# Reordering the attention pipeline of a fused attention, soft MoE and tanh-FFN kernel into cycles of one query tile

**Profile.** How to read it: one execution, slowest core, us unless ns; L and a number is a source line. 1 busy time by engine, 2 the same in 40 slices (tenths; PEclk the granted TensorE clock), 3 DMA queues, 4 the chain that set the end, 5 groups by cost and what they waited for, 6 DMA issues and landing times.

```text
span 456.4 us, 9725 instructions
## 1 busy us (share of the span) xinstructions
PE 443.9 (97%) x3491; PEld 356.4 (78%) x3491; DVE 341.9 (75%) x780; ACT 353.0 (77%) x677; POOL 162.2 (36%) x230
## 2 busy tenths in 40 slices
PE   8999999999999999999999999889999999999996
PEld 7788888898888888988988534355788888888885
DVE  4777677767867776777776576379999899979991
ACT  7787888878878888788776154188999999999961
POOL 4242551633515525245000010025455455535530
PEclk9999999999999999999999999989999999999999
DMA  8228329175283471842954999930000200020002
GB/s 310 74 56 307 101 46 348 38 231 182 47 316 83 120 274 40 278 141 48 394 226 162 378 422 421 419 157 0 2 0 1 93 1 2 0 93 0 1 1 92
DMA packets 23743, 67.37 MB, mean 148 GB/s; under 512 B 2704, under 2 KB 11792, under 8 KB 18576
## 3 DMA queue, kind: packets, MB, share of 16 engines
q1 hardware_dynamic: 23472, 66.60, 41.1%
q10 hardware_dynamic: 224, 0.16, 0.1%
HBM read 58.09 MB, written 3.15 MB: 134 GB/s over the span
## 4 chain that ended last, share of the span: by engine, by line
PE 91%; DMA 4%; DVE 2%; ACT 1%; issue 1%; SPq 0%; POOL 0%; DVEq 0%; ACTq 0%; POOLq 0%
PE b L1010 15%; PE b L995 14%; PE b L1200 10%; PE b L1201 10%; PE b L1202 10%; PE b L982 9%; PE b L983 7%; DMA ring_b<-in_w 4%; PE b L1118 3%; PE b L965 3%; PE b L1187 2%; PE b L1028 2%; PE b L1052 1%; PE b L1032 1%; PE b L1226 1%
## 5 line engine op out<-in xcount | busy, mean ns | idle before, releaser
L753 DVE TENSOR_REDUCE st<-b 128x1 f32<-128x768 f32 x96 | 91.4, 952 | 57.9 <-PE b L983 57.9
L465 POOL TENSOR_TENSOR uu<-uu,sq 128x256 f32<-128x256 f32 x94 | 70.8, 776 | 103.2 <-ACT uu L602 103.2
L508 ACT ACTIVATE probs<-b,st 128x768 f32<-128x768 f32 x96 | 95.0, 989 | 11.1 <-DVE st L756 7.9
L519 ACT ACTIVATE pt<-b 128x512 f32<-128x512 f32 x96 | 56.9, 592 | 36.2 <-PE b L995 36.2
L995 PE MATMUL b<-const,probs 128*128 128x128 f32 x576 | 78.8, 273 | 0.0
L1200 PE MATMUL b<-woh,gh 128*128 128x512 f32 x192 | 76.0, 396 | 0.0
L1201 PE MATMUL b<-wol,gh 128*128 128x512 f32 x192 | 75.2, 392 | 0.0
L982 PE MATMUL b<-kt,qt 96*128 96x384 f32 x192 | 74.1, 386 | 0.8 <-ACT probs L508 0.5
L995 PEld LDWEIGHTS b<-const,probs 128*128 128x128 f32 x576 | 66.6, 141 | 5.5 <-DVE pt L765 0.3
L426 POOL TENSOR_TENSOR kt<-raw,kt 64x256 fp32r<-64x256 f32 x48 | 33.8, 728 | 99.2 <-ACT kt L478 99.2
L983 PE MATMUL b<-kt,qt 128*128 128x384 f32 x192 | 65.3, 340 | 0.0
(11 more groups left out here) (132 smaller groups left out, 780.1 us busy)
## 6 DMA issues: line engine op xcount, KB each, us to landing
ring<-in_w SPq DMA_DIRECT2D x16, 1024.0 KB, 9.2
ring_b<-in_w SPq DMA_DIRECT2D x9, 1024.0 KB, 8.1
raw<-in_k SPq DMA_DIRECT2D x16, 384.0 KB, 4.3
raw<-in_q SPq DMA_DIRECT2D x16, 384.0 KB, 4.3
ring_n<-in_w SPq DMA_DIRECT2D x4, 1024.0 KB, 11.4
wo_raw<-in_w_out SPq DMA_DIRECT2D x4, 1024.0 KB, 9.6
win<-in_w_in SPq DMA_DIRECT2D x4, 1024.0 KB, 12.1
ring_x<-in_w SPq DMA_DIRECT2D x3, 1024.0 KB, 9.7
```

What stands on the lines that cost most here:

```text
L465: ins = pool.tensor_tensor(uu[:, r, cols], uu[:, r, cols], sq[:, r, cols], ALU.mult)
L508: act.activation(probs[:, h].rearrange("p (a n) -> p a n", a=2), score[h][:, :].rearrange("p (a n) -> p a n", a=2)[:, :, 0:HALF], ACT.Exp, ...
L519: act.activation(pt[:, n % 2, h, 0:PT_A], turned(u)[:, 0:PT_A], ACT.Copy).then_inc(pt_a, 1)
L753: dve.tensor_reduce(neg, score[h][:, :].rearrange("p (a n) -> p a n", a=2)[:, :, 0:HALF], AX.XY, ALU.max, negate=True).then_inc(max_done, 1)
```

**Starting point.**

- median of 3 runs: 458.38 us (458.24 to 458.42)
- profiled execution, span: 456.4 us
- TensorE matmul busy: 443.9 us (97%)
- ScalarE busy: 353.0 us (77%)
- VectorE busy: 341.9 us (75%)
- GpSimd busy: 162.2 us (36%)

**Task.**

```python
# batch 2, heads 8, seq 768, head_dim 64, proj (64, 6)
q_bits = (q @ proj > 0); k_bits = (k @ proj > 0)      # 6 bits: the bucket of a row
mask = bucket(q_bits)[:, :, :, None] == bucket(k_bits)[:, :, None, :]
scores = where(mask, q @ k.T / sqrt(64), -1e9)
attn = exp(scores - max(scores)); attn /= sum(attn) + 1e-9
x = (attn @ v) as (1536, 512)
# soft MoE: 8 experts of 4 slots, widths 512 -> 1024 -> 512
logits = x @ phi; d = softmax over tokens; c = softmax over slots
x = c @ experts(d.T @ x)
# FFN 512 -> 2048 -> 512
h = x @ w_in; out = (h - tanh(h)) @ w_out
```

**Modification.** The steps of one unit become cycles of one query tile of both heads, on TensorE, ScalarE and VectorE. In cycle c TensorE does: scores of unit 2c-1 and of unit 2c, transposes of unit 2c-2, bucket bits if due, the product with V of tile c-2, the output of tile c-3, transposes of unit 2c-1. ScalarE does: copy of transposes 2c-2, exponentials 2c-1 and 2c, copy of output c-2, copy of transposes 2c-1, one preparation. VectorE: row maxima 2c-1 and 2c, copy 2c-2, bits, kept output c-3, denominators c-1, copy 2c-1.

```diff
@@ -241,12 +241,16 @@
             p, r = divmod(u, UNITS)
             return p, r % 2, r // 2
 
-        def bits_step(w):
-
-            p, r = divmod(w, UNITS)
-            if r in (3, 7) and p + 1 < PAIRS:
-                return p + 1, (r - 3) // 4
+        def bits_in(c):
+
+            p, r = divmod(c, TILES)
+            if r in (2, 4) and p + 1 < PAIRS:
+                return p + 1, r // 2 - 1
             return None
+
+        def is_unit(u):
+            return 0 <= u < UNIT_ALL
+
 
         STEPS = CHUNKS * FT
 
@@ -488,13 +492,11 @@
                 act.wait_ge(bits_done, 2 * pair + h + 1)
                 act.activation(raw[0:D, 0, h], raw[0:D, 0, h], ACT.Copy, scale=SCALE).then_inc(q_scaled[h], 1)
 
-            def prepare(w):
-
-                p, r = divmod(w, UNITS)
-                for h in range(2):
-                    for n, what in enumerate((high_k, high_q, scale_q)):
-                        if p + 1 < PAIRS and r == 2 + 4 * h + n:
-                            what(p + 1, h)
+            def prepare(c):
+
+                p, r = divmod(c, TILES)
+                if p + 1 < PAIRS:
+                    (high_k, high_q, scale_q)[r % 3](p + 1, r // 3)
 
             def exp_unit(u):
                 _, h, _ = unit(u)
@@ -520,6 +522,8 @@
 
             def copy_ot(n):
                 act.wait_ge(pv_done, n + 1)
+                if n and n % LT == 0:
+                    act.wait_ge(x_written, n)
                 act.activation(xt[:, n % LT], ox[:, 0:P], ACT.Copy).then_inc(ot_copied, 1)
 
             def first_copy_qa(h):
@@ -540,14 +544,17 @@
                 high_q(0, h)
                 first_copy_qa(h)
                 first_query_masks(h)
-            for w in range(UNIT_ALL + 4):
-                if w < UNIT_ALL:
-                    exp_unit(w)
-                if w % 2 == 0 and w >= 4:
-                    copy_ot((w - 4) // 2)
-                if 1 <= w <= UNIT_ALL:
-                    copy_pt(w - 1)
-                prepare(w)
+            for c in range(OUT_ALL + 2):
+                if is_unit(2 * c - 2):
+                    copy_pt(2 * c - 2)
+                for u in (2 * c - 1, 2 * c):
+                    if is_unit(u):
+                        exp_unit(u)
+                if c >= 2:
+                    copy_ot(c - 2)
+                if is_unit(2 * c - 1):
+                    copy_pt(2 * c - 1)
+                prepare(c)
 
 
             for n, (t0, t1) in enumerate(((0, 4), (4, TOK))):
@@ -764,18 +771,21 @@
                 dve.wait_ge(pt_written, 2 * u + 2)
                 dve.tensor_copy(pt[:, n % 2, h, PT_A:S], turned(u)[:, PT_A:S]).then_inc(pt_b, 1)
 
-            def step(w):
-                if w % 2 and w >= 5:
-                    keep_output((w - 5) // 2)
-                if w + 1 < UNIT_ALL:
-                    row_max(w + 1)
-                if 1 <= w <= UNIT_ALL:
-                    copy_pt(w - 1)
-                if w % 2 and bits_step(w):
-                    stage_bits(*bits_step(w))
-                if w % 2 == 0 and 2 <= w <= UNIT_ALL:
-                    denominators((w - 2) // 2)
-                    inverses((w - 2) // 2)
+            def cycle(c):
+                for u in (2 * c - 1, 2 * c):
+                    if is_unit(u):
+                        row_max(u)
+                if is_unit(2 * c - 2):
+                    copy_pt(2 * c - 2)
+                if bits_in(c):
+                    stage_bits(*bits_in(c))
+                if c >= 3:
+                    keep_output(c - 3)
+                if 1 <= c <= OUT_ALL:
+                    denominators(c - 1)
+                    inverses(c - 1)
+                if is_unit(2 * c - 1):
+                    copy_pt(2 * c - 1)
 
             def first_masks(h):
 
@@ -790,11 +800,10 @@
                 first_masks(h)
                 low_q(h)
             dve.wait_ge(ones_set, 1)
-            row_max(0)
-
-            for w in range(UNIT_ALL + 4):
-                step(w)
-                if w == UNIT_ALL + 1:
+
+            for c in range(OUT_ALL + 3):
+                cycle(c)
+                if c == OUT_ALL + 1:
                     dve.wait_ge(lg_joined, joined_before[2 * PAIRS - 1])
                     dve.tensor_reduce(logits[:, TOK, :], lsum[:, 0:TOK - 1, :].rearrange("p t s -> p s t"), AX.X,
                                       ALU.max).then_inc(early_max, 1)
@@ -958,8 +967,8 @@
                 pe.wait_ge(k_loaded[h], 16 * (pair + 1))
                 if r:
                     pe.wait_ge(bits_staged, r)
-                if TILES * (pair - 1) + 2 * h > 0:
-                    pe.wait_ge(x_stored, TILES * (pair - 1) + 2 * h)
+                if TILES * (pair - 1) + 2 * h > 1:
+                    pe.wait_ge(x_stored, TILES * (pair - 1) + 2 * h - 1)
                 for g in range(4):
                     side, a = divmod(g, 2)
                     ins = pe.matmul(mb[32 * g:32 * g + 32, 0:HALF], proj32[:, :],
@@ -1031,20 +1040,24 @@
                         ins.then_inc(lg_made, 1)
                 pe.transpose(tile_back(n), xt[:, n % LT], ident[:, :]).then_inc(x_written, 1)
 
-            bits_before = [2 + sum(1 for w in range(2 * n + 4) if bits_step(w)) for n in range(OUT_ALL)]
-
-            def step(w):
-                if 2 <= w + 1 < UNIT_ALL:
-                    scores(w + 1)
-                if 1 <= w <= UNIT_ALL:
-                    turn_probs(w - 1)
-                if w % 2:
-                    if bits_step(w):
-                        take_bits(*bits_step(w))
-                    if 3 <= w < UNIT_ALL + 3:
-                        weigh((w - 3) // 2)
-                elif w >= 4:
-                    turn_output((w - 4) // 2)
+            bits_before = [2 + sum(1 for c in range(n + 4) if bits_in(c)) for n in range(OUT_ALL)]
+
+            def cycle(c):
+                for u in (2 * c - 1, 2 * c):
+                    if u > 1 and is_unit(u):
+                        scores(u)
+                if is_unit(2 * c - 2):
+                    turn_probs(2 * c - 2)
+                if bits_in(c):
+                    take_bits(*bits_in(c))
+                if 2 <= c <= OUT_ALL:
+                    weigh(c - 2)
+                if c >= 3:
+                    turn_output(c - 3)
+                if is_unit(2 * c - 1):
+                    turn_probs(2 * c - 1)
+                if c == OUT_ALL + 1:
+                    weigh(c - 2)
 
             def warm_up(n):
 
```

**Forecast.** The matmul engine was taken to set the pace, with no matmul deleted. 458.4 us plus 1.1 us at the start plus 0.8 us in plain cycles gave 460.3 us, range 458.3 to 463.3.

**Outcome.** New time over old: 1.0052, so slower.

The changed kernel takes 460.28 us (median of 6 runs, 458.93 to 461.54) where the kernel before takes 458.26 us (median of 6 runs, 457.10 to 458.42). The ratio is 1.0052, 95% interval 1.0033 to 1.0072: 2.0 us slower.

A forecast was written before the change was run, and what follows sets the result against it.

The forecast's parts named there:

- TensorE sets the pace: Attention away from its first and last microseconds: the matmul engine has no idle rows, about 4.5 us per plain cycle stays.
- At the start copy, exponential and transposes are in a row: Start of attention: no product with V hides this sequence yet, so the fifth unit of scores starts later, 1.1 us lost.
- The loop from first transposes to second: Steady state: copy precedes the second head's exponential; 2.36 us against 2.3 us of matmul work, 0.8 us lost over 24 cycles.
- the strongest way to the other side: Matmul engine: adjacent score units and fewer alternations save some 0.06 us in each of 48 cycles, giving 456.7 us; faster 0.15.
- Masks and raw loads: Their later moments have slack of about 1 us and could add more time; no term in the sum.

**Why the prediction came out right, and for which reasons.**

The prediction was 460.3 us, slower by 1.9 us, and 460.28 us was measured, slower by 2.0 us. The total is better than its parts: one of its two losses was right in cause and size, the other was not there, and two effects outside the sum came to nearly the same. A unit below is one head's tile of 128 query rows; a plain cycle is one query tile of both heads without extra work.

**The main cause.** The new order delays the first product with V once by 1.04 us, and it lets a hold-up of VectorE by GpSimd reach TensorE, 2.56 us in all. Against this it saves 2.0 us on the matmul engine. In the trace the three make 1.6 us, and with 0.2 us that pass before the third unit's scores the expert layers begin 1.8 us later. The 2.56 us are shown by one edit: with VectorE's instruction after the row maximum split in two that read one column of one SBUF tensor each, and all else as in the changed kernel, the time from first to last product with V fell from 230.49 us to 227.93 us and the kernel took 457.8 us. Against the 229.93 us of the kernel before, those 227.93 us are the 2.0 us saved. Of these, 0.24 us is one hold-up of the same kind that the kernel before had; the order itself saves about 1.8 us.

**TensorE sets the pace, about 4.5 us stay per plain cycle.** Right: 4.50 us before, 4.45 us after.

**At the start copy, exponential and transposes are in a row: 1.1 us.** Right, 1.04 us. With unit 1's exponential put ahead of the first copy, and nothing else, that stretch fell from 6.69 us to 5.82 us. With the first copy put ahead of that exponential in the kernel before, it grew from 5.65 us to 6.79 us.

**The loop from first transposes to second costs 0 to 0.1 us in each of 24 plain cycles: 0.8 us.** Wrong as a cause, and the term was mis-sized. It was worked out as 0.63 + 0.60 + 1.13 = 2.36 us against 2.3 us of cover. At the start of the changed kernel, where nothing covers it, it measures 17.91 - 15.65 = 2.26 us, since the exponential starts 0.49 us after the copy, not 0.60 us. In a plain cycle TensorE has 42.67 - 40.30 = 2.37 us of work from the first transposes to the second. The loop fits under it, TensorE does not wait there, and plain cycles are faster than before. A step of 0.49 us between starts was charged with the duration of 0.60 us.

**What the 0.8 us should have been.** Two terms that the sum did not have, -2.0 and +2.56 us, together +0.56 us; that this is near 0.8 us is chance. The first was named, as the strongest way to the other side: adjacent scores and fewer changes between kinds of matmul, 0.06 us in each of 48 cycles, 456.7 us with the loss at the start kept. It happened (0.05 us each in plain cycles: 0.10 us from adjacent scores and 0.08 us from the transposes, less 0.14 us at the output's transpose). With the loss at the start kept and the hold-up cured the kernel took 457.8 us, with both cured 456.39 us. The second was near to a sentence of the prediction, that later moments for masks and loads had about 1 us of slack, but it was neither of these. It was the bucket bits, which must leave their PSUM bank before the output's transpose writes there: two hold-ups of 0.62 - 0.16 = 0.46 us and 0.47 - 0.16 = 0.31 us stood ahead of that point, and some 0.48 us of the 0.77 us reached TensorE (intervals of 4.93 us instead of 4.45 us). With GpSimd's work moved one cycle later the wait went and the time was 457.45 us; with most of that work left out, 457.34 us. The profile of before showed VectorE waiting 57.9 us for scores, and among them instances of that small instruction of up to 0.67 us instead of 0.16 us. Both were readable, and together they say that a hidden cost is covered only by idle time that the new order removes (8.7 us are left).

**Masks and raw loads.** No new wait of TensorE for either appears.

**What is not explained.** Medians vary more than attention's traces. From the start of the expert layers to the end of the span, the profiled executions fall into three groups. Seven have a granted clock of 1.00 there until the last microseconds and take 194.8 to 195.4 us. Four have one stretch of 3.4 us at 0.50, beginning between 304 and 308 us, and take 196.0 to 196.2 us. Three have two such stretches and take 197.5 to 197.6 us. So one stretch goes with about 1.2 us. In the kernel before it ran from 304.6 to 308.0 us; in the 4.6 us ahead of it TensorE was busy for 2.9 us, and in the changed kernel, where the clock stayed at 1.00, for 3.6 us of the same window. Why the clock falls in some executions was not examined.

**What to carry to other kernels.**

Before an engine with idle time is reordered, look for instructions of it that vary in length: the idle time may be what hides them, and a new order that fills it brings them to the path. In a chain of ScalarE steps take the distances between starts, not durations, and treat the first cycles apart, where the usual cover is missing: there the best order differed from the steady one, and a special case for one unit was worth 0.9 us. A cause found by moving work is only settled when the same wait also goes with the work left in place.

**What the runs showed of the hardware that was not expected.**

- VectorE's two-column scalar_tensor_tensor with two SBUF inputs took up to 0.69 us beside GpSimd's tensor_tensor, instead of 0.16 us. With that instruction split, a one-column tensor_scalar never took more than 0.155 us, or 0.205 us with a scalar pointer. The two-column tensor_scalar of the denominators is not so safe, though it reads one tensor: in the very run with the split it took 0.44 us beside GpSimd's tensor_scalar on the bits and 0.38 us beside a GpSimd tensor_tensor, where the median is 0.159 us. So what decides is not the number of inputs alone; the Trainium skill, "SBUF — State Buffer", section "SBUF: two separate sides", also names VectorE's 2-port modes as a user of the pair of ports that it shares with GpSimd, which no run here isolates. When the scalar_tensor_tensor started a moment ahead of GpSimd in the changed kernel (180.30 against 180.31 us) it took 0.16 us; the next one, inside GpSimd's work, took 0.40 us, and TensorE did not wait for the bits in that pair.
- A unit of scores costs 0.79 us of TensorE from start to start behind transposes and 0.81 us behind the product with V, but two units back to back cost 1.48 to 1.51 us: the first matmul of the second takes 0.18 us to the next, not 0.26 or 0.28 us. Six transposes ahead of the product with V cost 0.75 us, ahead of the output's transpose 0.65 us. The Trainium skill, "TensorEngine Tiling (Array Packing)", section "Tiling Modes", says that changing the tiling mode drains TensorE; the steps into and out of the 128x64 product agree in kind, but no run here isolates a drain.
- The split that took 2.56 us off the stretch from first to last product with V in the new order added 0.68 us to it in the old one: the same edit, different slack.
